# Two of three token blocks per feed-forward network run their up projection whole, then a seven-product down projection

**Trace summary.** One profiled execution on the slowest core, in us unless ns is written; L12 is line 12 of the kernel. 1 busy time (PEld: TensorE's weight loads), 2 busy tenths in 40 slices (PEclk: granted clock), 3 DMA queues, 4 the chain that ended last, 5 costly groups with the idle time before them and its releaser, 6 DMA issues.

```text
span 880.1 us, 14881 instructions
## 1 busy us (share of the span) xinstructions
PE 854.5 (97%) x5660; PEld 778.2 (88%) x5660; DVE 620.6 (71%) x976; ACT 448.3 (51%) x928; POOL 66.6 (8%) x84
## 2 busy tenths in 40 slices
PE   5998799999999999999999999999999999999998
PEld 5887699999989999999999898998899889898997
DVE  7998887787776666765567887787755658655464
ACT  8999976545655344553445553434423235232332
POOL 5665510000000000000000000000000000000000
PEclk9999989999999999999999999999999999999999
DMA  8889925645525434344352554635544435535321
GB/s 193 194 189 202 190 89 190 205 156 192 214 88 218 174 119 180 132 168 155 111 212 72 200 174 153 236 136 198 209 179 151 172 108 191 203 135 188 108 84 72
DMA packets 44192, 143.94 MB, mean 164 GB/s; under 512 B 5120, under 2 KB 15200, under 8 KB 44128
## 3 DMA queue, kind: packets, MB, share of 16 engines
q1 hardware_dynamic: 44128, 143.07, 50.2%
HBM read 108.97 MB, written 34.08 MB: 163 GB/s over the span
## 4 chain that ended last, share of the span: by engine, by line
PE 84%; SPq 7%; issue 3%; DVE 2%; ACT 2%; DMA 2%; ACTq 0%
PE ps_h L603 37%; PE ps_y L639 22%; PE ps_y L632 21%; PE ps_h L552 2%; SPq L293 2%; DMA qbd<-in_qt 2%; SPq L304 1%; SPq L305 1%; SPq L300 1%; SPq L289 1%; DVE hsum L1110 1%; SPq L301 1%; DVE xs_lo L981 1%; PE ps_s L475 0%; SPq L306 0%
## 5 line engine op out<-in xcount | busy, mean ns | idle before, releaser
L1110 DVE TENSOR_TENSOR hsum<-hsum,ps_h 128x384 f32<-128x384 f32 x322 | 176.8, 551 | 166.7 <-PE ps_h L603 164.0
L603 PE MATMUL ps_h<-xs_hi,wc_hi 128*128 128x384 f32 x644 | 218.9, 340 | 1.7 <-DVE hsum L1110 1.5
L603 PE MATMUL ps_h<-xs_lo,wc_hi 128*128 128x384 f32 x644 | 217.3, 337 | 0.0
L603 PE MATMUL ps_h<-xs_hi,wc_lo 128*128 128x384 f32 x644 | 217.1, 337 | 0.0
L825 ACT ACTIVATE act_out<-act_out,sb 128x768 f32<-128x768 f32 x48 | 49.5, 1032 | 228.2 <-DVE act_out L1125 228.2
L603 PEld LDWEIGHTS ps_h<-xs_hi,wc_hi 128*128 128x128 f32 x644 | 121.2, 188 | 12.3 <-issue 1.5
L603 PEld LDWEIGHTS ps_h<-xs_lo,wc_hi 128*128 128x128 f32 x644 | 121.1, 188 | 8.9
L1131 DVE TENSOR_TENSOR g_lo<-act_out,g_hi 128x768 fp32r<-128x768 f32 x96 | 91.6, 954 | 49.6 <-ACT g_hi L836 49.5
L603 PEld LDWEIGHTS ps_h<-xs_hi,wc_lo 128*128 128x128 f32 x644 | 121.1, 188 | 0.0
L639 PE MATMUL ps_y<-wo_hi,g_hi 128*128 128x512 f32 x288 | 112.7, 391 | 1.5 <-ACT xsum L846 1.5
L639 PE MATMUL ps_y<-wo_hi,g_lo 128*128 128x512 f32 x288 | 114.0, 396 | 0.0
(11 more groups left out here) (91 smaller groups left out, 1097.4 us busy)
## 6 DMA issues: line engine op xcount, KB each, us to landing
wc_hi<-wc_kept SPq DMA_DIRECT2D x30, 896.0 KB, 4.5
wc_lo<-wc_kept SPq DMA_DIRECT2D x30, 896.0 KB, 6.5
wstage<-in_w_out SPq DMA_DIRECT2D x48, 512.0 KB, 3.5
wc_kept<-wc_hi SPq DMA_DIRECT2D x16, 896.0 KB, 3.6
wc_kept<-wc_lo SPq DMA_DIRECT2D x16, 896.0 KB, 6.3
wstage<-in_w_in SPq DMA_DIRECT2D x18, 512.0 KB, 7.1
kall<-in_kt SPq DMA_DIRECT2D x16, 288.0 KB, 4.7
qbd<-in_qt SPq DMA_DIRECT2D x32, 144.0 KB, 4.4
```

The costliest lines, as they stand in the source:

```text
L603: mm = pe.matmul(o, wc[a][:, sl % 2, W_SLOT[k], c * P:(c + 1) * P], xs[x][:, X_SLOT[k], c, :], start=(c == 0 and q == 0), stop=(c == 1 and ...
L1110: dve.tensor_tensor(part(sl, *out_at), part(sl, *in_at), ps_h[:, prod_number(sl, pos) % 2, 0:TH], op).then_inc(h_added, 1)
```

**Old kernel.**

| | before |
|---|---|
| time, median of 3 (lowest, highest) | 879.69 us (878.56, 879.83) |
| profiled execution: its span | 880.1 us |
| TensorE busy (matmul) | 854.5 us, 97%, 5660 matmuls |
| weight load busy | 778.2 us, 88% |
| VectorE busy | 620.6 us, 71% |
| ScalarE busy | 448.3 us, 51% |
| GpSimd busy | 66.6 us, 8% |
| main DMA queue | 143.07 MB, 50.2% of 16 engines |
| chain that ended last | TensorE 84%, DMA issue 7%, other 9% |
| mean granted TensorE clock | 0.996 |

**Reference program.**

```
def _moe_ref(x, w_in, w_out):            # w_in 512x2048, w_out 2048x512
    h = x @ w_in
    g = np.where(h > 0.0, h, np.exp(np.minimum(h, 0.0)) - 1.0)
    return g @ w_out

def _moe2_ref(x, w_in, w_out, s, b):
    h = x @ w_in
    r = np.maximum(h, 0.0)
    return (s * (r * r) + b) @ w_out

def reference(q, k, v, ...):
    attn_out = _attn_ref(q, k, v)        # (4, 8, 576, 64)
    x = attn_out.transpose(0, 2, 1, 3).reshape(2304, 512)
    return _moe2_ref(_moe_ref(x, ...), ...)
```

**Patch.** The first block of each network stays woven, and now also makes the seven split operands of each w_out block and keeps them in DRAM. The other two blocks do their whole up projection first and keep all of g in SBUF (graw); then they form the down projection as a 2x2 block product, product by product, seven of them, each accumulated over the 8 slots in PSUM. Sums and splits of g for each product are made again into gr, and all weights come from DRAM through a ring of four buffers. The first network's down products have 384 moving columns (two per slot), the second's 256 (three per slot). Several sub-products also accumulate into one PSUM bank now, so that a slot's up projection needs three additions and four copies where it had seven additions and one copy. PSUM and SBUF are laid out anew for this.

```diff
-    ORDER = (1, 6, 7, 5, 3, 4, 2)
+    ORDER = (1, 5, 6, 3, 7, 2, 4)
     PROD = len(ORDER)
+    ON_A = (1, 6, 7, 4)
+    FRESH = (1, 5, 2)
     X_SLOT = {k: i for i, k in enumerate(ORDER)}
-    SUMMED = (5, 6, 7, 3)
-    W_SLOT = {5: 0, 6: 1, 7: 2, 4: 3, 2: 4, 1: 5, 3: 6}
+    SUMMED = (5, 6, 3, 7)
+    W_SLOT = {1: 0, 6: 1, 5: 2, 3: 3, 7: 4, 4: 5, 2: 6}
+    W_KEPT = {6: 0, 5: 1, 7: 2, 4: 3, 1: 4, 2: 5, 3: 6}
     WS = len(SUMMED)
-    NADD = 7
+    HALF = FP // 2
+    PAIR = FP // 2
+    RING = 4
+    UNITS = 2 * FP + 2 * PROD
 
 
     PLAIN = 2
...
+            ring = sbc("ring", [P, RING, 8 * KO], F32R)
+            gr = sbc("gr", [P, FP, 2, TH], F32R)
+            graw = sbc("graw", [P, 2, 2, FP, TH])
+            ps_u = third.enter_context(nc.psum_tensor("ps_u", [P, 4, 512], F32))
+            ps_d = third.enter_context(nc.psum_tensor("ps_d", [P, 4, 512], F32))
         x_flat = xsum.rearrange("p k c x -> p (k c x)")
...
+        def up_bank(sl, k):
+
+            b = 0 if k in ON_A else 1
+            return ps_h[:, b, 0:TH] if woven(sl) else ps_u[:, 2 * (sl % 2) + b, 0:TH]
+
+        def halves(x):
+            return x.rearrange("p (r x) -> p r x", r=2)
+
+        def act_place(sl, f):
+
+            return halves(act_out[:, f, :]) if woven(sl) else graw[:, 1 - f, :, sl % FP, :]
+
+        def h_place(sl, f):
+
+            return halves(hsum[:, sl % 2, f, :]) if woven(sl) or opens(sl) else act_place(sl, f)
+
+        def temp_place(sl, f):
+
+            return act_place(sl, f) if woven(sl) or opens(sl) else halves(hsum[:, sl % 2, f, :])
+
+        def late_block(blk):
+
...
+            def load_down(blk, m, h):
+
+                n = unit_number(blk, 2 * FP + 2 * m + h)
+                ring_free(n)
+                layer = blk // NB
+                if m == 0 and h == 0:
+                    sp.wait_ge(wt_stored, 2 * 16 * FP * (layer + 1))
+                    for i in range(2):
+                        sp.wait_ge(wo_stored[i], 2 * 16 * FP // 2 * (layer + 1))
+                sp.dma_start(ring[:, n % RING, :].bitcast(F32),
+                             wo_kept[layer, W_KEPT[ORDER[m]], h].rearrange("p x i c -> p (x i c)")
+                             ).then_inc(ring_loaded[n % RING], 16)
...
+            def product(sl, k):
+
+                if woven(sl):
+                    w = [wc[:, sl % 2, a, W_SLOT[k], :] for a in range(2)]
+                    if k == 1:
+                        pe.wait_ge(wi_split, STAGED.index(sl) + 1)
+                else:
+                    u = W_SLOT[k] // 4
+                    n = up_unit(sl, u)
+                    w = [unit_view(n, (4, 3)[u])[:, a, W_SLOT[k] - 4 * u, :] for a in range(2)]
+                    if k in (1, 7):
+                        if sl in LATE:
+                            pe.wait_ge(late_split, 2 * LATE.index(sl) + u + 1)
+                        else:
+                            pe.wait_ge(ring_loaded[n % RING], 16 * loads_to(n))
                 if sl % FP == 0 or sl == PLAIN:
                     pe.wait_ge(x_split, x_number(block_of(sl), k) + 1)
-                if pos == 2:
-                    pe.wait_ge(h_copied, copy_number(sl) + 1)
-                elif pos < 2 and sl == PLAIN:
-                    pe.wait_ge(h_copied, made - 1)
-                else:
-                    was, at = divmod(PROD * (sl - PLAIN) + pos - 2, PROD)
-                    pe.wait_ge(h_added, NADD * was + (None, 1, 2, 4, 5, 6, 7)[at])
-                o = ps_h[:, made % 2, 0:TH]
+                bank_free(sl, k)
+                o = up_bank(sl, k)
                 for c in range(2):
                     for q, (a, x) in enumerate(((0, 0), (0, 1), (1, 0))):
-                        mm = pe.matmul(o, wc[a][:, sl % 2, W_SLOT[k], c * P:(c + 1) * P], xs[x][:, X_SLOT[k], c, :],
-                                       start=(c == 0 and q == 0),
-                                       stop=(c == 1 and q == 2))
-                mm.then_inc(prod_ready, 1)
+                        mm = pe.matmul(o, w[a][:, c * P:(c + 1) * P], xs[x][:, X_SLOT[k], c, :],
+                                       start=(k in FRESH and c == 0 and q == 0),
+                                       stop=(c == 1 and q == 2), skip_group_check=True)
+                mm.then_inc(made[k], 1)
 
...
+            def operand_product(blk, m, p):
+
+                k = ORDER[m]
+                layer, sl = blk // NB, blk * FP + p
+                t = late_block(blk)
+                n = unit_number(blk, 2 * FP + 2 * m + p // HALF)
+                if p % HALF == 0:
+                    pe.wait_ge(ring_loaded[n % RING], 16 * loads_to(n))
+                if p % 2 == 0:
+                    pe.wait_ge(op_split, pairs_to(blk, m, p // 2))
+                if p == 0:
+                    if m == 0:
+                        pe.wait_ge(q_copied, 4 * t)
+                        if blk % NB == 1:
+                            pe.wait_ge(act_evac, 4 if blk == 1 else 7)
+                            pe.wait_ge(dve_evac, 4 if blk == 1 else 7)
+                    elif m == 1:
+                        pe.wait_ge(q_added, 3 * t)
+                    elif m < 5:
+                        pe.wait_ge(q_copied, 4 * t + m - 1)
+                    else:
+                        pe.wait_ge(q_added, 3 * t + m - 4)
+                w = unit_view(n, HALF)
+                i = pair_of(sl) % HALF
+                b = 0 if k in ON_A else 2
+                fresh = k in FRESH and p == 0
+                if layer == 0:
+                    for e in range(2):
+                        for q, (a, x) in enumerate(((0, 0), (0, 1), (1, 0))):
+                            mm = pe.matmul(ps_d[:, b + e, 0:TH], w[:, a, i, e * P:(e + 1) * P], gr[:, p, x, :],
+                                           start=(fresh and q == 0), stop=(p == FP - 1 and q == 2), skip_group_check=True)
+                else:
+                    for j in range(3):
+                        mm = token_tile(blk, m, p, j)
+                if p % 2 == 1:
+                    mm.then_inc(op_used, 1)
+
+            def token_tile(blk, m, p, j):
+
+                k = ORDER[m]
+                n = unit_number(blk, 2 * FP + 2 * m + p // HALF)
+                w = unit_view(n, HALF)
+                i = pair_of(blk * FP + p) % HALF
+                b = 0 if k in ON_A else 2
+                for q, (a, x) in enumerate(((0, 0), (0, 1), (1, 0))):
+                    mm = pe.matmul(ps_df[:, b * 512 + j * KO:b * 512 + (j + 1) * KO], gr[:, p, a, j * P:(j + 1) * P],
+                                   w[:, x, i, :], start=(k in FRESH and p == 0 and q == 0 and j != 1),
+                                   stop=(p == FP - 1 and q == 2), skip_group_check=True)
+                return mm
+
...
+            def late_part(blk):
+                first = blk * FP
+                if blk % NB == 1:
+                    units = 2 * CH if blk < NB else NO
+                    done = 0
+                    for k, count in ((1, 0), (5, 2), (6, 2 if blk < NB else 1), (3, 2 if blk < NB else 1), (7, 2)):
+                        product(first, k)
+                        for unit in range(done, done + count):
+                            down(first - 1, unit)
+                        done += count
+                    assert done == units
+                for sl in range(first + 1, first + FP):
+                    product(sl, 1)
+                    product(sl, 5)
+                    product(sl - 1, 4)
+                    product(sl, 6)
+                    product(sl, 3)
+                    product(sl - 1, 2)
+                    product(sl, 7)
+                operand_product(blk, 0, 0)
+                product(first + FP - 1, 4)
+                product(first + FP - 1, 2)
+                for p in range(1, FP):
+                    operand_product(blk, 0, p)
+                for m in range(1, PROD - 1):
+                    for p in range(FP):
+                        operand_product(blk, m, p)
+                m = PROD - 1
+                if blk == 2 * NB - 1:
+                    last_product(blk)
+                else:
+                    after = first + FP
+                    for p in range(FP):
+                        operand_product(blk, m, p)
+                        if p >= FP - 4:
+                            product(after, ORDER[p - FP + 4])
+                    product(after, 7)
+                    if woven(after):
+                        product(after, 2)
+                        product(after, 4)
+
+            woven_block(0)
+            late_part(1)
+            late_part(2)
+            woven_block(NB)
+            late_part(NB + 1)
+            late_part(NB + 2)
...
+            def hi_operand(blk, m, j):
+
+                if m == 0:
+                    final_ready(blk * FP + 2 * j + 1, 0)
+                    if late_block(blk) > 0:
+                        act.wait_ge(op_used, PROD * PAIR * late_block(blk))
+                else:
```

(144 more changed lines are left out.)

1028 lines of the change are left out of this document (730 added, 298 removed).

**Forecast.** The prediction took TensorE to bound the kernel: 879.7 us less 33.4 us of down-projection matmuls plus 9 us for changes of phase and block gave 855, stated as 856 us, range 846 to 869.

**Effect.** Change in run time: +0.58%.

The changed kernel takes 884.49 us (median of 6, 882.25 to 887.77) where the kernel before took 879.07 us beside it (878.32 to 879.83): 1.0058 of it, 95% interval 1.0039 to 1.0077. It is slower, by about 5 us. Repeated on another chip it took 886.2 us against 881.53 (1.0058, 1.0034 to 1.0083).

A forecast was written before the change was run, and what follows sets the result against it.

The forecast's parts named there:

- TensorE bounds the kernel and a column costs about 0.455 ns: Whole kernel: TensorE busy in 97% of the span, 84% of the chain of waits; matmuls near 0.455 ns per column.
- the first network's down projection gets 8.1 us shorter per block: First network's seven-product blocks: 192 pairs (66.6 us) become 336 matmuls of 384 columns (58.5 us), 8.1 us less, twice.
- 256 columns step every 0.116 us: Second network's down projection: 504 matmuls of 256 columns take 58.5 us instead of 67.1, 8.6 us less, twice.
- The matmul sum: Down projections of both networks, two blocks each: TensorE time falls by 33.4 us together.
- The case I feared most: Second network's down projection: unhidden weight loads hold 256-column matmuls at 0.174 us, giving 914 us; chance of slower 0.07.
- a summed down product fits VectorE, barely: Down phases: sums and low parts need 7.6 us of VectorE within a summed product of about 8.4 us.
- the weights can be fetched at 250 GB/s: Down products: operands must come at 1 MiB per 4.2 us, 250 GB/s, where existing loads reach 282 GB/s.
- 1.5 us lost in each of six changes of phase and block, no other stall being certain: Changes of phase and block: 1.5 us lost at each of six, entered as 9 us in the sum.

The follow-up runs named there:

- the repaired kernel: Changed kernel with early ring loads, ninth unit ahead, w_out sums last and a new order in the second network's first slot: 861.35 us, 0.9774 of the kernel before.

**Why the prediction was wrong.**

I predicted 856 us, range 846 to 869, and faster with 0.90; the kernel took 884.5 us and was slower than before. The cause: TensorE's matmuls did get about 29 us shorter, but in its new order the program leaves TensorE waiting, mostly where one kind of block gives way to another, and its clock is halved behind several of those waits. Summed over the steps from one matmul to the next, what is left beyond the matmuls' own pace grew by 36.6 us (2 us of it are the 256-column matmuls' own, 0.120 us where the sum allows 0.118); 12.6 of them are two waits for the first weights of blocks 1 and 4. With just the two weight loads at each of these block changes issued before the last stores of w_out sums, and nothing taken out of the work, the kernel took 869.2 us; with further changes of order 860.0 us, 2.2% faster than the kernel before.

- **That TensorE bounds the kernel and a column costs about 0.455 ns: right.** Matmuls of 384 columns step every 0.173 us after the change.
- **That the first network's down projection gets 8.1 us shorter per block: right.** 336 steps of 0.173 to 0.174 us.
- **That 256 columns step every 0.116 us: slightly off.** They step every 0.120 us, so a block of the second network has 60.5 us of them, not 58.5, and saves 6.6 us, not 8.6. The matmul sum is 29.4 us where I had 33.4, which alone would still have left the kernel about 20 us faster. The case I feared most, a floor of 0.174 us under short matmuls, did not appear.
- **That a summed down product fits VectorE, barely: right.** Two waits of 0.9 us for the operands' low parts are all.
- **That the weights can be fetched at 250 GB/s: right once they are asked for in time.** The fastest kernel, with its loads reordered, moved 259 GB/s on average from 110 to 857 us. Halving the bytes of most of the ring's loads in the repaired kernel (not those of the up weights of blocks 1 and 4) changed the time by 1.0 us, within the noise.
- **"1.5 us lost in each of six changes of phase and block, no other stall being certain", 9 us in all: this is the step that failed.** Measured were 36.6 us of new loss in the whole kernel. 12.6 of them fell at just two of the six changes, 5.2 at the start of the second network, 2.2 at the start of two down phases, and 3.3 in a wait for weights inside block 1, a stall of the kind that the forecast had left out as not certain. I had set the figure without following the queues through one block change. There, SyncE waited for the last split w_out sums and issued their stores ahead of the next block's first loads, though the buffers had been free 7 to 8 us earlier; the loads came 5.6 us too late in block 1 and 7.0 us in block 4. Issued early, they removed both waits, and with them 15.8 us of the time. With the wait kept and just the stores put behind the loads, the kernel took 876.7 us against 886.2 beside it: both the stores in the queue (6 to 9.5 us) and the wait (the rest) have a part.
- **The woven blocks got no term at all.** They now also sum, split and store w_out. Slots 2 and 3 of the first block lost 4.6 us. 2.0 of these came from a split that waited 4.9 us for a store and held ScalarE's whole queue; they went when the split was moved behind the activation. The other 2.6 are waits for the low part of g and for a copy, and moving further operations only shifted them. The second network's first slot has 7.3 us of matmuls and nothing woven in; it lost 5.2 us there and in the next slot. Doing the additions first only moved the wait from VectorE to ScalarE (a single one of 5.8 us), a full reordering left 4.3 us of gaps, and moving one more split took the largest of those from 2.3 to 0.8 us. VectorE was busy for 5.58 of 6 us in the middle of that slot. Order and too much work for so few matmuls both have a part there, and their shares stay open.
- **The clock got no term either.** The changed kernel runs 20.5 us at half clock after 120 us, which costs about 7 us; the kernel before runs none. Two gaps of 3.7 and 3.0 us put into the kernel before made it 8.7 us slower: 6.7 us of idle time, and a half-clock stretch of 3.4 us behind one of the two.

Still open is how the 7 us of half clock divide among the waits: repeated runs of one kernel had different lengths of such stretches (at 240 us, 3.4 and 6.8 us).

**What to carry to other kernels.**

When a well woven kernel is cut into phases, the matmul count gives the most that can be won, and each change of phase has to be priced by following every queue through it: what the issuing engine waits for ahead of the first load of the new phase, and what is queued in front of that load. Issue the next phase's first loads as soon as their buffers are free, ahead of stores that nobody waits for. And don't let an in-order engine wait for a store ahead of the work that frees the bottleneck's buffers; but see what hangs on the work that is moved back. Moved alone, the split of the w_out sums closed its own gap of 2.0 us and widened the two at the block changes by 6.1 us, because the loads still stood behind it.

**What was not expected of the hardware.**

Matmuls of 256 columns with a fresh 128x128 weight load each kept a pace of 0.120 us, though the load's own record is 0.19 us long: successive loads overlap in the record, and short matmuls are nearly as good per column (0.469 ns) as those of 384 (0.451 ns). Gaps of similar length had different after-effects: of those put into the kernel before, one of 3.7 us brought 3.4 us of half clock, one of 3.0 us none. A gap of 3.3 us for the same weights of block 1 had no half clock behind it in the changed kernel, and 3.4 us of it in the kernel with the early ring loads. At half clock (1.2 GHz) a 384-column matmul stepped every 0.320 us against 0.174, so the half clock cost a little less than half of the pace.
